# Who issues the stores of a fused attention and mixer kernel: SyncE or ScalarE

### Which function is being tuned?

```python
# attention: 4 batches x 8 heads, 576 positions, 64 per head
cum = np.cumsum(np.maximum(s, 0.0), axis=-1)
bias = -(cum[:, :, :, None] - cum[:, :, None, :])
scores = np.where(causal, -1e9, scale * (q @ k.T) + np.minimum(bias, 0.0))
x = softmax(scores) @ v                      # to (B, S, 512)
# gated channel mix
xk = mu_k * x + (1.0 - mu_k) * x_prev        # x_prev: x moved by one position
xr = mu_r * x + (1.0 - mu_r) * x_prev
kk = np.maximum(xk @ w_k, 0.0)
y = 1.0 / (1.0 + np.exp(-(xr @ w_r))) * (kk * kk @ w_v)
# mixer
u = y + (np.maximum(y^T @ w_tok1, 0.0) @ w_tok2)^T
out = u + np.maximum(u @ w_ch1, 0.0) @ w_ch2
```

### What was edited?

The function that stores the gated results goes from SyncE's program to ScalarE's for the first six of the eight turns, one store at a time, in the slot after the one with the product. The last store of a turn falls in slot 0 of the next. The last two turns' stores stay where they were. The first credit on the semaphore `stored` moves along.

```diff
@@ SyncE
-            sp.sem_inc(stored, CT * 16)
...
                 load_pair(p)
                 if p + 1 < PAIRS:
                     load_pair(p + 1)
-                store_gated((p - 5) // 2)
@@ ScalarE
             credit(act, ACT_READS, [m_read_act])
+            credit(act, CT * 16, [stored])
...
+            def store_gated(step, c):
+                if step < STEPS - 2:
+                    act.wait_ge(m_read_dve, reach(step, CT, c + 1))
+                    nc.scalar.dma_start(mixed_v[step, c, :, :], gate[:, c, :]).then_inc(stored, 16)
+
             def gated(step, u):
+                for c in range(CT):
+                    if VALUE_DONE[c] + 1 == u:
+                        store_gated(step, c)
+                    if step and VALUE_DONE[c] + 1 == u + TURN_SLOTS:
+                        store_gated(step - 1, c)
                 for g, tiles in GATED[u]:
```

### Where does the old version spend its time?

How to read it: one execution, slowest core, us unless ns; L and a number is a source line. 1 busy time by engine, 2 the same in 40 slices (tenths; PEclk the granted TensorE clock), 3 DMA queues, 4 the chain that set the end, 5 groups by cost and what they waited for, 6 DMA issues and landing times.

```text
span 920.5 us, 16464 instructions
## 1 busy us (share of the span) xinstructions
PE 875.0 (95%) x5797; PEld 769.7 (84%) x5797; DVE 515.2 (56%) x1193; ACT 377.8 (41%) x950; POOL 396.7 (43%) x684
## 2 busy tenths in 40 slices
PE   5876889999999999999999999999999999999998
PEld 4665678888899988998899997888888888888898
DVE  3667577878878788788766754124322422242232
ACT  2575576557565675656634442121111112111111
POOL 4575888766967769677755615400000000000000
PEclk9997799999999999999999999999999999999999
DMA  4661212141131320413013114100110020010010
GB/s 103 196 182 39 64 42 52 28 104 40 45 100 27 86 58 20 98 46 87 1 46 154 46 53 163 51 1 1 46 52 1 23 75 1 1 47 1 1 46 24
DMA packets 79968, 51.74 MB, mean 56 GB/s; under 512 B 60240, under 2 KB 69072, under 8 KB 79888
## 3 DMA queue, kind: packets, MB, share of 16 engines
q1 hardware_dynamic: 79888, 50.70, 19.0%
HBM read 41.17 MB, written 9.51 MB: 55 GB/s over the span
## 4 chain that ended last, share of the span: by engine, by line
PE 76%; issue 7%; POOL 7%; DVE 5%; ACT 4%; DMA 1%; SPq 1%; DVEq 0%; POOLq 0%; ACTq 0%
PE psum L174 57%; PE psum L782 6%; PE psum L738 4%; PE psum L753 3%; POOL sq L661 2%; ACT z L970 2%; POOL v_hl L584 1%; PE psum L719 1%; DVE p_t L1174 1%; DVE z L1156 1%; POOL z L598 1%; PE psum L763 1%; POOL k_lo L665 1%; PE psum L849 1%; PE psum L836 1%
## 5 line engine op out<-in xcount | busy, mean ns | idle before, releaser
L1314 DVE SCALAR_TENSOR_TENSOR hid_lo<-psum,hid_hi 128x512 fp32r<-128x512 f32 (+1 forms) x60 | 38.3, 638 | 154.5 <-ACT hid_hi L1081 154.5
L1081 ACT ACTIVATE hid_hi<-psum 128x512 fp32r<-128x512 f32 (+1 forms) x60 | 33.3, 555 | 201.5 <-PE psum L174 201.5
L598 POOL TENSOR_SCALAR z<-cum_k,cum_qp 128x128 f32<-128x128 f32 (+4 forms) x160 | 92.5, 587 | 47.5 <-DMA cum_k<-cum_scratch 34.7
L970 ACT ACTIVATE z<-z,z_min 128x128 f32<-128x128 f32 (+4 forms) x160 | 95.0, 596 | 36.2 <-DVE z_min L1156 36.0
L174 PE MATMUL psum<-u_hi,c_hi 128*128 128x512 f32 (+1 forms) x240 | 90.3, 376 | 0.0
L174 PE MATMUL psum<-hid_hi,c_hi 128*128 128x512 f32 (+1 forms) x240 | 90.0, 375 | 0.0
L174 PE MATMUL psum<-hid_hi,c_lo 128*128 128x512 f32 (+1 forms) x240 | 88.6, 369 | 0.0
L174 PE MATMUL psum<-u_hi,c_lo 128*128 128x512 f32 (+1 forms) x240 | 88.6, 369 | 0.0
L174 PE MATMUL psum<-hid_lo,c_hi 128*128 128x512 f32 (+1 forms) x240 | 88.6, 369 | 0.0
L174 PE MATMUL psum<-u_lo,c_hi 128*128 128x512 f32 (+1 forms) x240 | 88.6, 369 | 0.0
L1156 DVE CUSTOM_DVE_ANT_0 z<-psum,z 128x128 f32<-128x128 f32 (+4 forms) x160 | 70.5, 478 | 24.8 <-PE psum L738 18.1
(11 more groups left out here) (131 smaller groups left out, 2171.9 us busy)
## 6 DMA issues: line engine op xcount, KB each, us to landing
cum_k<-cum_scratch SPq DMA_DIRECT2D x32, 288.0 KB, 3.6
q_raw<-in_q SPq DMA_DIRECT2D x32, 144.0 KB, 2.6
k_raw<-in_k SPq DMA_DIRECT2D x32, 144.0 KB, 3.0
mixed_scratch<-gate SPq DMA_DIRECT2D x32, 144.0 KB, 1.8
x_t<-mixed_scratch SPq DMA_DIRECT2D x8, 576.0 KB, 4.6
out<-o_sb SPq DMA_DIRECT2D x18, 256.0 KB, 2.0
v_raw<-in_v SPq DMA_DIRECT2D x32, 128.0 KB, 2.3
c_raw<-in_moe_w_ch SPq DMA_DIRECT2D x4, 768.0 KB, 6.5
```

The lines of the kernel that those rows point to most:

```text
L598: done = nc.gpsimd.tensor_scalar(z_view(h, i), cum_k[0:r, h, 0:n], -1.0, cum_qp[0:r, i, h:h + 1], ALU.mult, ALU.add)
L970: nc.scalar.activation(w, w, ACT.Exp, bias=z_min[0:SIZE[i], h, i:i + 1], scale=-1.0, accum_out=z_sum[0:SIZE[i], p % 2, i, h:h + 1]).then_i ...
L1081: nc.scalar.activation(hid[f % 3][0][:, 0, 0:WIDTH[j]], s_bank[f % 2][:, 0:WIDTH[j]], ACT.Relu)\
L1314: nc.vector.scalar_tensor_tensor(lo, s_bank[f % 2][:, 0:WIDTH[j]], 0.0, hi.bitcast(F32), ALU.max, ALU.subtract).then_inc(hid_lo, 1)
```

### How long did it take before?

| what | value |
| --- | --- |
| median of 3 runs | 924.64 us (921.2 to 925.49) |
| span of the profiled execution | 920.5 us |
| TensorE busy | 875.0 us (95%) |
| VectorE, ScalarE, GpSimd busy | 515.2, 377.8, 396.7 us |
| chain that ended last, by engine | TensorE 76%, issue 7%, GpSimd 7%, VectorE 5%, ScalarE 4%, DMA 1% |
| stores of the gated results | 32 of 144 KB, 1.8 us from issue to landing |

### What happened to the run time?

Slower: a run takes 0.62% more time than it did.

The changed kernel took 930.89 us (median of 8 runs, 927.21 to 934.54), the kernel before 924.87 us in the same series (8 runs). The ratio is 1.0062, 95% interval 1.0034 to 1.0091: slower by 0.6%, 6.0 us between the medians. Ratios and intervals here are estimated from the single runs and need not be the quotient of two medians.

What follows compares the result with a forecast made beforehand. The prediction took TensorE to set the pace in the six turns, busy 54.29 of 55 us in one. From 924.6 us it took 2 us gain and added 0.5 us cost: about 923 us, range 917 to 928.

Steps and rivals of the forecast that it cites:

- the next turn's gate comes two slots after the last store, which lands in 1.8 us: At turn borders: with this spacing (a slot is 2.8 us), the cost to the end is near zero, perhaps 0.5 us.
- the forecast's cost of near zero, perhaps 0.5 us: The cost to the end from 24 store issues on ScalarE, added to the forecast sum as 0.5 us.
- What the change removes: In the six turns, GpSimd's waits for cum_k, 26.5 us, behind SyncE's stores; gain 0.3 us per turn, 2 us in all.
- What it adds to ScalarE itself: In the six turns, 24 issues, about 0.35 us each, 1.4 us per turn, with no waiting for products.
- The rival that the prediction named: ScalarE stalls before exponentials and copies, 0.4 us at 24 stores, 5 us reaching TensorE: 929.5 us; chance of slower 0.14.

### Why was the prediction wrong?

The forecast was 923 us, with a chance of 0.63 for a time within 0.5% of before and 0.14 for a slower one; measured were 930.89 us against 924.87 us, ratio 1.0062 (1.0034 to 1.0091), past the forecast's upper bound of 928 us.

**The main cause** of the slower time is one border between two turns. SyncE's stores of the sixth turn had also held back the mixer's first weight loads (3.7 MB), which stand behind them in SyncE's order. With the stores on ScalarE those loads left at 479.46 us, ahead of the last two stores (481.43 and 484.63 us), and kept the transfer engines full (share 0.98 to 1.06 of them, about 380 to 420 GB/s, from 486 to 490 us). The next turn's gate, which reuses the stored buffer, waited 5.91 us for a store; TensorE stood idle 4.61 us and came back at 1.2 GHz for 24 matmuls, about 2.6 us more. The changed kernel with one wait in front of these loads, until the sixth turn's four stores have landed, took 922.48 us against 922.75 us (ratio 0.9997, 0.9967 to 1.0027). The kernel before with the loads put ahead of its last two stores of that turn, and nothing on ScalarE, took 934.02 us (ratio 1.0088, 1.0057 to 1.0119).

**The step that failed** is "the next turn's gate comes two slots after the last store, which lands in 1.8 us"; on it stood the forecast's cost of near zero, perhaps 0.5 us, where the medians differ by 6.0 us. The 1.8 us are a median over the kernel before, whose order gave the stores of five of the moved turns no traffic beyond a pair's loads, and those of the sixth turn the queue ahead of the big loads. After the change that border's last two stores landed 7.9 and 7.0 us after their issue, and the gate started 7.1 us after the last issue. Three things were missed. The store's time was carried over as if it belonged to the store, when it belonged to what else was under way. And the only loads that the forecast followed forward were a pair's, not those that stand behind the last of the moved stores. And two slots are not the same time at every border: at the first five borders of the changed kernel the gate started 5.4 to 5.5 us after the last store's issue (200.46 - 195.06 us at the first), but at the sixth, where the pairs' work has run out, only 2.6 us after it even with the loads held back (486.89 - 484.28 us). With 5.4 us to spare the same landing would have cost the gate about 1.6 us, an estimate from these numbers.

**What the change removes** was told rightly and was worth nothing. GpSimd's waits for `cum_k` in 175 to 470 us went from 26.5 us to none, and 24.9 us of waits for ScalarE and TensorE came instead: it was ahead of the others already. The forecast gave 2 us of gain for it. With the stores of the first five turns alone on ScalarE the time was 924.0 us against 922.75 us (ratio 1.0003, 0.9978 to 1.0028), so a gain of that size is not shown. The first five turns were 0.87 us shorter in the changed kernel's profile (295.50 us against 296.37 us), but as short when SyncE issued their stores (295.51 us).

**What it adds to ScalarE itself** was told nearly rightly. The issues took 0.33 us each at the median. The forecast had ScalarE never wait for a product; it did wait once, 2.65 us in front of the sixth turn's last store, and it cost nothing that could be measured: with the loads held back that wait stayed (2.61 us) and the time was 922.48 us against 922.75 us.

**The rival that the prediction named** for a slower kernel, 0.4 us of stall at each of the 24 stores with half of it reaching TensorE, 929.5 us, came near the measured time by luck: its mechanism is not what happened. Four stores alone, those of the sixth turn, gave 930.59 us (ratio 1.0079, 1.0052 to 1.0106), and the other 20 alone no loss (924.0 us).

A queue of its own protected the store only in part. On ScalarE's queue the last 144 KB store, which met the loads of SyncE's queue, landed 7.0 us after its issue and not 1.8 us. The Trainium skill says in "DMA: Bandwidth & Descriptors", section "Issuing engines are not separate DMA queues", that transfers started by different engines run on the same 16 transfer engines and interleave; the traces agree. Where the last two stores stood behind the loads on SyncE's queue, the gate started 18.4 us after the turn's first product (488.84 - 470.46 us), with them on ScalarE's queue 16.1 us after it (491.75 - 475.63 us), and before 11.3 us (482.46 - 471.17 us). The loads left 3.8 us after that product in both cases (474.28 and 479.46 us), so a queue of its own took back 2.3 of 7.1 us.

On the clock, the rows show a granted clock of 1.00 while TensorE was idle from about 487.6 to 490 us, 0.86 as the mean of the next 2 us and 0.50 from 492 to 498 us with TensorE busy again, in a stretch where the kernel before held 1.00. The Trainium skill says in "TensorE: Matmul & The Clock Gate", section "What's actually happening", that the clock has two levels and falls to 1.2 GHz after idleness; the traces with a wait in front of the gate agree, and those without one stay at 1.00 there.

### What carries over to other kernels?

An issue that waits in a queue also holds back all that stands behind it, and this can be what keeps a large transfer away from a small urgent one. Before an issue is moved, list every transfer behind it in its old queue, up to the end and with its size, and ask when each will now start and which small transfer, with a wait on its landing, will be in flight by then. If the order was worth something, keep it as an explicit wait: one line gave the loss back here (922.48 us against 922.75 us before).

### What did the runs show of the hardware?

An idle time of 4.61 us at one place cost TensorE about 7.2 us, since a third of the loss is the half clock behind it; with 7.19 us idle in the kernel of before with its loads moved ahead, the clock fell in the same way (0.50 from 488 to 492 us, with the first matmul after the idle time at 489.30 us). Transfer engines that are full (share 1.01 to 1.03) did not by themselves slow TensorE: with the loads held back it ran through them at a granted clock of 1.00, 2.4 GHz. And a queue of its own did not save a small store from big loads: 144 KB landed 7.0 us after its issue, when the 3.7 MB on the other queue were nearly through.
